# Rational activation of a fused convolution and feed-forward kernel: the numerator built from the denominator's square

**Profiler page.** The page is one execution under the profiler, slowest core; times in us unless marked ns, Lnnn a source line. Parts: engine busy times, 40 slices in busy tenths (PEclk is TensorE's granted clock), DMA queues, the critical chain, the costliest instruction groups (busy, mean ns, idle before and its releaser), DMA issues.

```text
span 1354.9 us, 19118 instructions
## 1 busy us (share of the span) xinstructions
PE 1313.9 (97%) x6944; PEld 1183.6 (87%) x6944; DVE 1179.1 (87%) x826; ACT 1266.8 (93%) x1042; POOL 1073.5 (79%) x675
## 2 busy tenths in 40 slices
PE   6399999999999999999999999999999999999998
PEld 3298999999999999999999999999999999999998
DVE  6478899889989888988998988988988988988876
ACT  4489999999999999999999999999999999999997
POOL 7777888888888888888888888888888888887422
PEclk9699999999999999999999999999999999999999
DMA  6344454464464464454465455455445446444332
GB/s 212 79 88 94 118 137 100 113 137 92 106 137 114 99 137 111 90 134 117 96 137 120 90 125 125 100 124 130 90 115 134 101 114 137 87 105 104 82 70 70
DMA packets 35710, 151.45 MB, mean 112 GB/s; under 512 B 3952, under 2 KB 10352, under 8 KB 35696
## 3 DMA queue, kind: packets, MB, share of 16 engines
q0 software_dynamic: 18288, 99.88, 37.4%
q1 hardware_dynamic: 17120, 51.39, 11.4%
q10 hardware_dynamic: 288, 0.00, 0.0%
HBM read 38.80 MB, written 12.58 MB: 38 GB/s over the span
## 4 chain that ended last, share of the span: by engine, by line
PE 89%; ACT 4%; POOL 3%; DMA 2%; issue 1%; DVE 1%; SPq 0%; POOLq 0%; ACTq 0%
PE ops L722 46%; PE hps L712 41%; DMA den<-beta 1%; POOL conv L337 1%; POOL prod L333 1%; PE hps L688 1%; ACT num L514 1%; PE hps L695 1%; ACT den L480 1%; ACT beta L509 1%; ACT den L506 1%; DMA xwin<-in_x_windows 1%; ACT den L483 1%; DVE num L645 0%; PE ops L789 0%
## 5 line engine op out<-in xcount | busy, mean ns | idle before, releaser
L722 PE MATMUL ops<-wo,gate 128*128 128x192 f32 x4072 | 695.6, 327 | 19.7 <-DVE xt_hl L601 17.1
L722 PEld LDWEIGHTS ops<-wo,gate 128*128 128x128 f32 x4072 | 674.1, 190 | 37.2 <-DVE xt_hl L601 17.6
L645 DVE TENSOR_TENSOR num<-num,hps 128x1536 f32<-128x1536 f32 (+1 forms) x192 | 301.4, 1570 | 136.6 <-ACT num L514 136.6
L337 POOL TENSOR_TENSOR conv<-conv,prod 128x768 f32<-128x768 f32 (+1 forms) x192 | 397.3, 2069 | 15.0
L629 DVE SCALAR_TENSOR_TENSOR gate<-num,coef,den 128x1536 f32<-128x1536 f32 x191 | 396.6, 2076 | 9.2 <-ACT den L483 8.2
L333 POOL TENSOR_TENSOR prod<-xwin,taps 128x768 f32<-128x768 f32 (+1 forms) x192 | 337.3, 1757 | 3.5
L648 DVE SCALAR_TENSOR_TENSOR num<-num,coef,hps 128x1536 f32<-128x1536 f32 (+1 forms) x192 | 314.3, 1637 | 6.8
L514 ACT ACTIVATE num<-hps,coef 128x1536 f32<-128x1536 f32 (+1 forms) x192 | 286.7, 1493 | 0.0
L480 ACT ACTIVATE den<-den 128x1536 f32<-128x1536 f32 x191 | 258.3, 1352 | 22.4 <-DMA den<-beta 22.4
L483 ACT ACTIVATE den<-den 128x1536 f32<-128x1536 f32 x191 | 257.4, 1348 | 5.1
L355 POOL DMA_DIRECT2D den<-beta x127 | 111.9, 881 | 186.2 <-ACT beta L509 170.8
(11 more groups left out here) (66 smaller groups left out, 751.2 us busy)
## 6 DMA issues: line engine op xcount, KB each, us to landing
den<-beta POOLq DMA_DIRECT2D x127, 768.0 KB, 5.8
xwin<-in_x_windows SPq DMA_DIRECT2D x32, 960.0 KB, 4.7
out<-out_sb SPq DMA_DIRECT2D x31, 384.0 KB, 5.8
taps_raw<-in_weight_gen SPq DMA_DIRECT2D x32, 112.0 KB, 5.5
num<-in_w_in SPq DMA_DIRECT2D x4, 512.0 KB, 9.8
wo<-in_w_out SPq DMA_DIRECT2D x1, 1536.0 KB, 14.4
out<-out_sb SPq DMA_DIRECT2D x2, 192.0 KB, 1.9
coef<-in_a ACTq DMA_DIRECT2D x1, 2.0 KB, 2.9
```

What stands on the lines that cost most here:

```text
L337: pool.tensor_tensor(conv[parity][:, cols], conv[parity][:, cols], prod[k % 2][:, cols], ALU.add).then_inc(conv_steps, 1)
L645: dve.tensor_tensor(slot(num, g), slot(num, g), h_of(q), ALU.mult).then_inc(num2_ready, 1)
L722: last = pe.matmul(ops[:, j // 2, (j % 2) * D:(j % 2 + 1) * D], gate[:, g % GATE_RING, n * COLS + j * P:n * COLS + (j + 1) * P], wo[:, c, ...
```

**Timings so far.**

| | TensorE | VectorE | ScalarE | GpSimd |
|---|---|---|---|---|
| busy us in the profiled execution | 1313.9 | 1179.1 | 1266.8 | 1073.5 |
| share of the span | 97% | 87% | 93% | 79% |

**Reference program.**

```python
# _attn_ref: w = softmax of weight_gen over 7 taps, a causal weighted sum per head
out = np.einsum('bshk,bskhg->bshg', w, x_unf)
# _moe_ref, on x = out reshaped to 16384 x 192
h = x @ w_in                       # 192 -> 2048
P = a[0] + a[1] * h + a[2] * h2 + a[3] * h3
Q = 1.0 + np.abs(b[0]) * np.abs(h) + np.abs(b[1]) * h2
g = P / (Q + 1e-06)
return (g @ w_out).astype(np.float32)
```

**Modification.** ScalarE writes b1 h² into `beta` and then b0 |h| into `den`, for all groups, and no longer writes `num`. VectorE computes odd = (`beta` + a1 b1/a3) h, which reads h from PSUM and releases it, and then num = `beta` (a2/a3) + odd, whose operands all lie in SBUF. So the numerator comes out scaled by b1/a3, and `wo` is multiplied once by a3/b1 on GpSimd, after the first two tiles' convolutions and ahead of the first group. A few one-column operations prepare the constants. Groups 1 and 4 add `beta` to `den` on VectorE, without GpSimd's pass over them; the other four still do so by DMA. The last group of all is added on GpSimd.

```diff
-POOL_GROUPS = ()
-DMA_GROUPS = (0, 2, 3, 5)
+LEAST = 1e-18
+DVE_GROUPS = (1, 4)
...
         def wait_q(engine, t, q):
 
-            if isinstance(t, int) and t == TILES - 1 and q == GROUPS - 1:
+            if last_of_all(t, q):
                 engine.wait_ge(last_q_by_pool, 1)
-                return
-            if q in DMA_GROUPS:
-                engine.wait_ge(q_by_dma[DMA_GROUPS.index(q)], 16 * t + 16)
-                return
-            by_pool = q in POOL_GROUPS
-            per_tile = len(POOL_GROUPS) if by_pool else GROUPS - len(POOL_GROUPS) - len(DMA_GROUPS)
-            before = sum((n in POOL_GROUPS) == by_pool for n in range(q + 1) if n not in DMA_GROUPS)
-            engine.wait_ge(q_by_pool if by_pool else q_by_dve, per_tile * t + before)
-
-        def wait_beta(engine, t, q):
-
-            per_tile = GROUPS - len(DMA_GROUPS)
-            engine.wait_ge(beta_by_pool, per_tile * t + sum(n not in DMA_GROUPS for n in range(q + 1)))
+            elif q in DVE_GROUPS:
+                engine.wait_ge(q_by_dve, len(DVE_GROUPS) * t + DVE_GROUPS.index(q) + 1)
+            else:
+                engine.wait_ge(q_by_dma[q], 16 * t + 16)
...
-            pool.wait_ge(coef_ready, 1)
-
-            def group(t, odd, q, first):
-
-                if by_dma(t, q):
-                    n = DMA_GROUPS.index(q)
-                    g = place(odd, q)
-                    pool.wait_ge(square_ready, len(DMA_GROUPS) * t + n + 1)
-                    pool.sem_inc(pool_passed, 1)
-                    pool.dma_start(slot(den, g), slot(beta, g), accum_op=ALU.add).then_inc(q_by_dma[n], 16)
+            pool.wait_ge(lead_steps, 6)
+            pool.wait_ge(wo_loaded, 16)
+            pool.tensor_scalar(wo[:, :, :], wo[:, :, :], lead[:, 0:1], lead[:, 2:3], ALU.mult,
+                               ALU.mult).then_inc(wo_scaled, 1)
+
+            def group(t, odd, q):
+
+                if q in DVE_GROUPS:
                     return
-                if not first or q >= BETA_RING:
-                    wait_q(pool, t if q >= BETA_RING else t - 1, (q - BETA_RING) % GROUPS)
+                g = place(odd, q)
                 pool.wait_ge(abs_ready, GROUPS * t + q + 1)
                 pool.sem_inc(pool_passed, 1)
-                g = place(odd, q)
-                pool.tensor_scalar(slot(beta, g), slot(den, g), absb[:, 1:2], absb[:, 0:1],
-                                   ALU.mult, ALU.add).then_inc(beta_by_pool, 1)
-                if isinstance(t, int) and t == TILES - 1 and q == GROUPS - 1:
-                    pool.wait_ge(beta_by_pool, (GROUPS - len(DMA_GROUPS)) * TILES + 1)
-                    pool.tensor_tensor(slot(den, g), slot(den, g), slot(beta, g), ALU.mult).then_inc(last_q_by_pool, 1)
-
-            def product(t, odd, q):
-
-                wait_beta(pool, t, q)
-                g = place(odd, q)
-                pool.tensor_tensor(slot(den, g), slot(den, g), slot(beta, g), ALU.mult).then_inc(q_by_pool, 1)
+                if last_of_all(t, q):
+                    pool.tensor_tensor(slot(den, g), slot(den, g), slot(beta, g), ALU.add).then_inc(last_q_by_pool, 1)
+                else:
+                    pool.dma_start(slot(den, g), slot(beta, g), accum_op=ALU.add).then_inc(q_by_dma[q], 16)
...
-                    if by_dma(t, q):
-                        if first and q == DMA_GROUPS[0]:
-                            act.wait_ge(root_ready, 1)
-                        act.activation(slot(den, g), h_of(q), ACT.Abs, scale=absb[:, 0:1]).then_inc(abs_ready, 1)
-                        if not first or q >= BETA_RING:
-                            wait_q(act, t if q >= BETA_RING else t - 1, (q - BETA_RING) % GROUPS)
-                        act.activation(slot(beta, g), h_of(q), ACT.Square, scale=root[:, 2:3]).then_inc(square_ready, 1)
-                    else:
-                        act.activation(slot(den, g), h_of(q), ACT.Abs).then_inc(abs_ready, 1)
                     if first and q == 0:
+                        act.wait_ge(root_ready, 1)
                         act.wait_ge(wi_lo_ready, 2 * PIECES)
-                    act.activation(slot(num, g), h_of(q), ACT.Identity, scale=coef[:, 3:4],
-                                   bias=coef[:, 2:3]).then_inc(lin_ready, 1)
+                    if not first or q >= BETA_RING:
+                        wait_q(act, t if q >= BETA_RING else t - 1, (q - BETA_RING) % GROUPS)
+                        act.wait_ge(num_ready, i - BETA_RING + 1)
+                    act.activation(slot(beta, g), h_of(q), ACT.Square, scale=root[:, 2:3])
+                    act.activation(slot(den, g), h_of(q), ACT.Abs, scale=absb[:, 0:1]).then_inc(abs_ready, 1)
...
+            dve.tensor_scalar(absb[:, 1:2], absb[:, 1:2], LEAST, None, ALU.max).then_inc(b1_ready, 1)
             pre_conv()
+            dve.tensor_scalar(lead[:, 0:1], coef[:, 3:4], 0.0, 2.0, ALU.is_ge, ALU.mult).then_inc(lead_steps, 1)
+            dve.wait_ge(lead_steps, 1)
+            dve.scalar_tensor_tensor(lead[:, 1:2], lead[:, 0:1], -1.0, coef[:, 3:4], ALU.add,
+                                     ALU.mult).then_inc(lead_steps, 1)
+            dve.wait_ge(lead_steps, 2)
+            dve.tensor_scalar(lead[:, 1:2], lead[:, 1:2], LEAST, None, ALU.max).then_inc(lead_steps, 1)
+            dve.wait_ge(lead_steps, 3)
+            dve.scalar_tensor_tensor(lead[:, 0:1], lead[:, 0:1], -1.0, lead[:, 1:2], ALU.add,
+                                     ALU.mult).then_inc(lead_steps, 1)
+            dve.wait_ge(b1_ready, 1)
+            dve.reciprocal(lead[:, 2:3], absb[:, 1:2]).then_inc(lead_steps, 1)
+            dve.wait_ge(lead_steps, 4)
+            dve.reciprocal(lead[:, 1:2], lead[:, 0:1]).then_inc(lead_steps, 1)
+            dve.wait_ge(lead_steps, 6)
+            dve.tensor_tensor(lead[:, 3:4], absb[:, 1:2], lead[:, 1:2], ALU.mult).then_inc(lead_steps, 1)
+            dve.wait_ge(lead_steps, 7)
+            dve.tensor_scalar(poly[:, 0:2], coef[:, 0:2], lead[:, 3:4], None, ALU.mult).then_inc(poly_ready, 1)
+            dve.tensor_scalar(poly[:, 2:3], coef[:, 2:3], lead[:, 1:2], None, ALU.mult).then_inc(poly_ready, 1)
...
-                dve.scalar_tensor_tensor(slot(gate, g), slot(num, g), coef[:, 0:1], slot(den, g),
+                dve.scalar_tensor_tensor(slot(gate, g), slot(num, g), poly[:, 0:1], slot(den, g),
                                          ALU.add, ALU.mult).then_inc(gate_ready, 1)
...
-                    dve.wait_ge(lin_ready, i + 1)
-                    dve.tensor_tensor(slot(num, g), slot(num, g), h_of(q), ALU.mult).then_inc(num2_ready, 1)
-                    dve.wait_ge(num2_ready, i + 1)
-
-                    dve.scalar_tensor_tensor(slot(num, g), slot(num, g), coef[:, 1:2], h_of(q), ALU.add,
-                                             ALU.mult).then_inc(h_used, 1)
-                    if q not in POOL_GROUPS + DMA_GROUPS:
-                        wait_beta(dve, t, q)
-
-                        dve.tensor_tensor(slot(den, g), slot(den, g), slot(beta, g), ALU.mult).then_inc(q_by_dve, 1)
+                    dve.wait_ge(abs_ready, i + 1)
+                    dve.scalar_tensor_tensor(slot(num, g), slot(beta, g), poly[:, 1:2], h_of(q), ALU.add,
+                                             ALU.mult).then_inc(odd_ready, 1)
+                    dve.wait_ge(odd_ready, i + 1)
+                    dve.scalar_tensor_tensor(slot(num, g), slot(beta, g), poly[:, 2:3], slot(num, g), ALU.mult,
+                                             ALU.add).then_inc(num_ready, 1)
+                    if q in DVE_GROUPS:
+                        dve.tensor_tensor(slot(den, g), slot(den, g), slot(beta, g), ALU.add).then_inc(q_by_dve, 1)
...
-                        pe.wait_ge(h_used, i - 1)
+                        pe.wait_ge(odd_ready, i - 1)
...
-                        pe.wait_ge(wo_loaded, 16)
+                        pe.wait_ge(wo_scaled, 1)
```

More of the change, by code:

```diff
@@ L90, in conv_rational_ffn @@
         root = sb("root", [P, 3])
+        poly = sb("poly", [P, 3])
+        lead = sb("lead", [P, 4])
         ident = sb("ident", [P, P])
@@ L189, in conv_rational_ffn @@
         abs_ready = sem("abs_ready")
[L190 to L193, removed]
+        q_by_dma = [sem(f"q_by_dma{n}") for n in range(GROUPS)]
+        b1_ready = sem("b1_ready")
+        lead_steps = sem("lead_steps")
+        poly_ready = sem("poly_ready")
+        wo_scaled = sem("wo_scaled")
         root_log = sem("root_log")
@@ L198, in conv_rational_ffn @@
         root_ready = sem("root_ready")
-        num2_ready = sem("num2_ready")
-        h_used = sem("h_used")
         q_by_dve = sem("q_by_dve")
-        q_by_pool = sem("q_by_pool")
+        odd_ready = sem("odd_ready")
+        num_ready = sem("num_ready")
         ln_ready = sem("ln_ready")
@@ L221, in after_dmas, with last_of_all @@
             return 8 * s + (16 - 8 * parity)
-        def by_dma(t, q):
-            return q in DMA_GROUPS and not (isinstance(t, int) and t == TILES - 1 and q == GROUPS - 1)
```

(37 more changed lines are left out.)

**After the run.** Slower: a run takes 13.0% more time than it did.

The changed kernel takes 1531.94 us (median of four runs, 1523.09 to 1535.57) against 1354.46 us of the kernel before: 1.1302 times, 95% interval 1.1269 to 1.1334. The added 177 us lie in the steady stretch, not at the ends.

What follows compares the result with a forecast made beforehand. TensorE was taken to bound the steady stretch at 40.0 us a tile. 1354.3 + 6 (start) - 2 (last group) + 1 (rest of the start) gave about 1359 us, range 1352 to 1381 with 8 chances in 10.

Steps and rivals of the forecast that it cites:

- TensorE sets the pace in the steady stretch, and relieving ScalarE and GpSimd gains nothing there: Steady stretch: TensorE busy all 200 us, 40.0 us a tile; dropping ScalarE's linear pass and GpSimd's 2.6 us pass gains nothing.
- The new operation costs as much as the gate did before, 2.47 us at 1536 columns: VectorE, steady tiles: the numerator operation with both operands in SBUF was expected to take 2.47 us, like the gate.
- the sum for VectorE's added work, +3.3 us a tile at most: VectorE, steady tiles: the changed operations, 1024-column forms included, add at most about 3.3 us, taking 36.2 us to 39.5.
- Since GpSimd loses a pass, I expect the SBUF operations to be stretched less: Steady tiles: less stretching of SBUF operations was to leave VectorE near 38 to 39.5 us, just inside TensorE's time.
- the forecast 39.5 us: Steady tile: VectorE's time after the change, up from 36.2 us, against TensorE's 40.0 us.
- VectorE over 40 us a tile was named as the upper end, but sized at 0.7 us: Steady tiles: contention with GpSimd might push VectorE 0.7 us over 40 us a tile, 22 us in all.
- The scaling of `wo` costs 7.5 us at the start, net +6: Start: scaling 3072 columns adds some 7.5 us before the first accumulating DMA; one ScalarE pass of 1.53 us leaves, net +6.
- The end is shorter by about 2 us: Last group: a ScalarE pass and a GpSimd pass ahead of the last gate go, about -2 us.

**Why the prediction was wrong.**

**TensorE sets the pace in the steady stretch, and relieving ScalarE and GpSimd gains nothing there: right only while VectorE keeps within 40.0 us a tile.** In every form in which it did, TensorE was busy all 200 us of a steady stretch, and the time was within 1% of before. In the changed kernel it did not: VectorE was busy 198.66 of 200 us, TensorE 176.93, and a tile took 46.6 us.

**The new operation costs as much as the gate did before, 2.47 us at 1536 columns: right in number, by luck.** It took 2.454 us, and the sum for VectorE's added work, +3.3 us a tile at most, held for the two numerator operations (3.1 us). But 1.82 us of the 2.454 were its own; the rest was waiting, which happened to be as long as the gate's before.

**"Since GpSimd loses a pass, I expect the SBUF operations to be stretched less": this is the step that failed.** They were stretched more, and that is the main cause of the 13%. A tile has eight VectorE operations with two SBUF inputs before the change (six gates and two multiplications) and fourteen after it (six gates, six numerator operations, two additions). The forecast kept the gate and the addition at their old durations or below. They grew, by 0.587 us for each of four gates of 1536 columns, 1.261 us for two of 1024 columns and 1.282 us for two additions: 2.3 + 2.5 + 2.6 = 7.4 us a tile in sum. Added to the forecast 39.5 us that is 46.9 us; measured were 46.3 us busy in a tile of 46.6 us, where TensorE needs 40.0. What stretched them is GpSimd, which VectorE waits for while both need SBUF. With its convolution cut to 24 columns and VectorE's program untouched, gate, second numerator operation and addition took 1.79, 1.82 and 1.22 us, and the kernel 1356.2 us; with the second numerator operation reading h from PSUM instead of SBUF, at the same number of elements, the kernel took 1353.6 us against 1355.8 us of the kernel before. With the accumulating DMA cut to 16 columns it stayed at 1531.8 us, so the DMA's traffic is not the cause.

The deeper error was to read a mean as a property of an operation. The 2.47 us of the gate before was 1.8 us of its own and a wait for whichever GpSimd operation was under way. Before, the gate was followed by two operations that read PSUM, during which GpSimd could run. After, the second numerator operation, the addition (in two of six groups) and the next gate follow one another, all with two SBUF inputs, and in one steady tile of the trace GpSimd gets a turn between each two of them. The means fit: at 1536 columns the numerator operation, first of its row, took 0.63 us more than undisturbed and the gate behind it 1.26 us; the addition at 1024 columns, second of its row, took 1.64 us more. So it is such operations, and those in a row above all, that had to be counted, and not the one pass that GpSimd loses. No run separates their number from their order, so the weight of the row is a reading. The Trainium skill tells of the turns themselves in "SBUF — State Buffer", section "Who interferes with whom": a VectorE instruction with two SBUF inputs contends with a GpSimd instruction that reads SBUF, one with at most one SBUF input (outside the modes that use both ports) does not, and what the two engines share is "an exclusive lock". The traces agree: the numerator operation took 1.82 us with h from PSUM and 2.45 us on SBUF, the gate 3.05 us where it takes 1.79 us undisturbed, and from 400 to 1000 us after the change the operation of a meeting that ended second did so always by one undisturbed duration, less 0.1 to 0.2 us, after the other engine's (1.60 to 1.64 us for VectorE at 1536 columns, 1.67 to 1.72 us for GpSimd's addition of 768).

**VectorE over 40 us a tile was named as the upper end, but sized at 0.7 us: right in kind, too small by nine times.** It was 6.6 us. An engine forecast at 39.5 of 40.0 us has no margin, and the range should have said what happens when each SBUF operation waits for up to a whole GpSimd operation of 1.8 us.

**The scaling of `wo` costs 7.5 us at the start, net +6: wrong.** With both numerator operations on PSUM, GpSimd took 2.91 us for the 3072 columns, 0.95 ns a column. In the changed kernel the same pass shows 4.42 us:

```profile
42.88 3.15 DVE L643 SCALAR_TENSOR_TENSOR num<-beta,poly,num 128x1536 f32<-128x1536 f32 x1
44.40 4.42 POOL L341 TENSOR_SCALAR wo<-wo,lead 128x3072 f32<-128x3072 f32 x1
```

It ends 2.79 us after VectorE's operation at 46.03, so it too waited its turn. The product was also taken low: 3072 columns at 2.6 ns are 8.0 us and not 7.5. The rate of 2.6 ns a column came from a pass of 2.6 us over 1024 columns that was itself more than half waiting: in the kernel before one such pass, of 2.53 us, started at 728.08 us while the gate ran until 729.54, and ended 1.07 us after it. Nor did the scaling cost anything that can be seen in the time: in the form with both operations on PSUM, cut to 16 columns it left 0.9986 of before against 0.9981 with it. TensorE began the second product at 66.27 us after the change, against 67.84 us before: the start became 1.6 us shorter, not 6 us longer.

**The end is shorter by about 2 us: wrong for the changed kernel.** From ScalarE's first read of the last group's h to the last evacuation of PSUM it was 15.8 us before and 16.3 us after. Two passes did go, but the last numerator operation met GpSimd's last addition and waited, and the last gates come behind it:

```profile
1515.26 3.46 POOL L352 TENSOR_TENSOR den<-den,beta 128x1536 f32<-128x1536 f32 x1 [11.10 <-ACT den L490]
1516.95 3.37 DVE L643 SCALAR_TENSOR_TENSOR num<-beta,poly,num 128x1536 f32<-128x1536 f32 x1
```

With h read from PSUM it took 1.82 us and the stretch 14.7 us, 1.1 us less than before.

**What to carry to other kernels.**

Count, for each pass of VectorE, how many operands come from SBUF while GpSimd is working: a second SBUF operand can cost a whole GpSimd operation, and where such passes stand in a row, GpSimd can come in between each two, as in the tile read here. Where a value exists in PSUM, read it there as often as the bank can be spared; here that alone was worth 178 us (1531.94 against 1353.63 us), with that half of `hps` released one operation later. And before a mean duration is carried to a new operation or a new rate, look for the same operation where the other engine is idle; if the two differ, the mean is a wait.

**What the hardware showed that was not expected.**

The wait does not depend on how small VectorE's operation is. While GpSimd built the convolution of the second tile at the start, one-column preparations in the changed kernel waited for the rest of GpSimd operations. The timeline after:

```profile
21.71 1.54 POOL L326 TENSOR_TENSOR conv<-xwin,taps 128x768 f32<-128x768 f32 x1
21.80 0.15 DVE L591 TENSOR_SCALAR lead<-lead 128x1 f32<-128x1 f32 x1
23.33 1.54 POOL L326 TENSOR_TENSOR prod<-xwin,taps 128x768 f32<-128x768 f32 x1
23.50 1.39 DVE L600 TENSOR_TENSOR lead<-absb,lead 128x1 f32<-128x1 f32 x1
24.93 1.86 DVE L602 TENSOR_SCALAR poly<-coef,lead 128x2 f32<-128x2 f32 x1
24.95 1.80 POOL L330 TENSOR_TENSOR conv<-conv,prod 128x768 f32<-128x768 f32 x1
```

L600, one column from two SBUF inputs, ends with GpSimd's L326 at 24.9 us. L602, two columns from one tensor and a scalar, ends with L330 at 26.8. L591, one column from one tensor, took 0.15 us beside a running L326. Why L602, with one tensor input, waits was not tried.

GpSimd's issue of the accumulating DMA took no longer: 0.88 us before and after. And the passage is steep: with GpSimd's operations a quarter narrower the loss was 0.2% instead of 13%, because VectorE came in at 39.5 us a tile, just under TensorE's 40.0.
